# Attention probabilities turned over by a product with a diagonal of reciprocals, and two reordered weight streams

### What does this kernel compute?

```python
scores = scale * q @ k.T + bias            # kept: n_global=8 first keys, n_local=96 last keys
a = exp(scores - max); a = a / (sum(a) + 1e-9); x = a @ v
for e in range(4):
    out += p[:, e:e+1] * (relu(x @ w1[e]) @ w2[e])
a = out @ w1;  b = out @ w2;  y = ((a * b) @ w3) @ w_out
```

### What was edited?

Four things. POOL no longer scales the probabilities (2 x 256 or 2 x 128 columns a unit); it builds two 128x128 diagonal matrices with the reciprocals (2 x 128 columns), and PE multiplies each tile of probabilities with the diagonal as an ordinary float32 matmul in place of the transpose. The diagonals have two buffers, so POOL waits for the turn-over of the unit two before. In the second batch's first expert the fourth `up` piece is loaded and split ahead of the four `out` pieces, as in the first batch. At the start, the low part of fold tile 1 moves from POOL to DVE, and ACT and DVE split all of w_out's pieces before other work (DVE's bias tables come later). PE no longer waits for four staged banks before the first scores, but for the two it writes.

```diff
     def gpsimd(self, pool, c):
-                w, r = self.width(u), u % 2 * 2
+                r = u % 2 * 2
                 pool.wait_ge(self.inverted, u // 2 + 1)
-                probs = self.pr[u % NS][:, 0:2 * w].rearrange("p (h k) -> p h k", h=2)
-                scale = self.rden[u // 2 % (NS // 2)][:, r:r + 2].rearrange("p (h k) -> p h k", k=1).to_broadcast([P, 2, w])
-                self.nc.gpsimd.tensor_tensor(probs, probs, scale, ALU.mult).then_inc(self.normed, 1)
+                if u >= 2:
+                    pool.wait_ge(self.turned, u - 1)
+                ident = self.setup.ident[:, :].rearrange("p (h k) -> p h k", h=1).to_broadcast([P, 2, P])
+                scale = self.rden[u // 2 % (NS // 2)][:, r:r + 2].rearrange("p (h k) -> p h k", k=1).to_broadcast([P, 2, P])
+                self.nc.gpsimd.tensor_tensor(self.diag[u % 2][:, :].rearrange("p (h k) -> p h k", h=2), ident, scale,
+                                             ALU.mult).then_inc(self.spread, 1)
...
     def turn_over(self, pe, u):
-        pe.wait_ge(self.normed, u + 1)
+        pe.wait_ge(self.spread, u + 1)
...
-            last = self.nc.tensor.transpose(self.ps_t[u % 2][:, cols], self.pr[u % NS][:, cols],
-                                            self.setup.ident[:, :])
+            cols, head = slice(m * P, (m + 1) * P), m // tiles
+            last = self.nc.tensor.matmul(self.ps_t[u % 2][:, cols], self.pr[u % NS][:, cols],
+                                         self.diag[u % 2][:, head * P:(head + 1) * P], start=True, stop=True)
...
     def pieces():
-                if n:
+                if e:
                     order += [("out", n), ("out", n + 1), ("up", g + 3), ("out", n + 2), ("out", n + 3)]
                 else:
-                    order += [("up", 3), ("out", 0), ("out", 1), ("out", 2), ("out", 3)]
+                    order += [("up", g + 3)] + [("out", n + j) for j in range(4)]
...
     def expert_gpsimd(self, pool, n):   # and expert_scalar likewise
-        if n:
+        if e:
             self.out_low(pool, "out", 4 * n)
...
     def scalar(self, act):              # Fold
-        for j in range(1, self.WIDE):
+        self.high_tile(act, 1)
+        for g in range(2, 6):
+            self.high_wo(act, g)
+        self.high_tile(act, 2)
+        for g in range(6, KF):
+            self.high_wo(act, g)
+        for j in range(3, self.WIDE + 1):
             self.high_tile(act, j)
-            for g in (2 * j, 2 * j + 1):
-                self.high_wo(act, g)
-        self.high_tile(act, self.WIDE)
...
         def _(pool):
-            for j in range(1, fold.WIDE + 2):
-                fold.low_tile(pool, j)
+            for j in range(2, fold.WIDE + 2):
+                fold.low_tile(pool, nc.gpsimd, j)
...
         def _(dve):
             fold.low_wo(dve, 1)
+            fold.low_tile(dve, nc.vector, 1)
+            for g in range(2, 6):
+                fold.low_wo(dve, g)
             setup.bias_cells(dve)
-            fold.low_wo(dve, 2)
             setup.bias_local(dve)
-            fold.low_wo(dve, 3)
+            for g in range(6, KF):
+                fold.low_wo(dve, g)
             setup.bias_kept(dve)
-            for g in range(4, KF):
-                fold.low_wo(dve, g)
-                for h in (2 * g - 8, 2 * g - 7):
-                    setup.bias_of(dve, h)
+            for h in range(H):
+                setup.bias_of(dve, h)
...
         def _(pe):
-                pe.wait_ge(fold.staged, fold.WIDE)
                 for c in turns:
+                    if c < -1:
+                        pe.wait_ge(fold.staged, 2 * (c + 4))
                     windows.tensor(pe, c)
```

More of the change, by code:

```diff
@@ L146, in load_tile @@
     def load_tile(self, sp, j):
[L147 to L150, removed]
+        self.wait_low(sp, j - self.WIDE)
         sp.dma_start(self.mt_raw[j % 4][:, :], self.m3t[j]).then_inc(self.mt_loaded[j % 4], 16)
@@ L198, in low_wo, with low_tile, wait_low @@
                                 ALU.subtract).then_inc(self.wo_lo, 1)
[L200 to L203, removed]
+    def low_tile(self, eng, on, j):
+        eng.wait_ge(self.mt_hi, j)
+        on.tensor_tensor(self.mt_l[j % 2][:, :], self.mt_raw[j % 4][:, :], self.mt_h[j % 2][:, :].bitcast(F32),
+                         ALU.subtract).then_inc(self.mt_lo if j > 1 else self.first_lo, 1)
+    def wait_low(self, eng, j):
+        if j < 2:
+            eng.wait_ge(self.first_lo, 2 + j)
+        else:
+            eng.wait_ge(self.mt_lo, j - 1)
     def step(self, f, g, j, col):
@@ L220, in first_half @@
             else:
-                pe.wait_ge(self.mt_lo, j)
+                self.wait_low(pe, j)
             pe.wait_ge(self.wo_lo, g + 1)
@@ L232, in later_step @@
         if g == 0:
-            pe.wait_ge(self.mt_lo, f)
+            self.wait_low(pe, f)
             if f > self.WIDE:
@@ L419, in __init__ @@
         self.pt = [sb(f"pt{s}", [P, 2 * WIN]) for s in range(2)]
+        self.diag = [at_high(nc, f"diag{s}", [P, 2 * P]) for s in range(2)]
         self.ps_s, self.ps_t, self.ps_o = bank[0:4], bank[4:6], bank[6]
@@ L427, in __init__ @@
         self.inverted = sem("inverted")
-        self.normed = sem("normed")
+        self.spread = sem("spread")
         self.turned = sem("turned")
@@ L557, in turn_over @@
     def turn_over(self, pe, u):
-        pe.wait_ge(self.normed, u + 1)
+        pe.wait_ge(self.spread, u + 1)
         if u >= 2:
             pe.wait_ge(self.odd_copied if u % 2 else self.even_copied, u // 2)
-        for m in range(2 * self.width(u) // P):
-            cols = slice(m * P, (m + 1) * P)
-            last = self.nc.tensor.transpose(self.ps_t[u % 2][:, cols], self.pr[u % NS][:, cols],
-                                            self.setup.ident[:, :])
+        tiles = self.width(u) // P
+        for m in range(2 * tiles):
+            cols, head = slice(m * P, (m + 1) * P), m // tiles
+            last = self.nc.tensor.matmul(self.ps_t[u % 2][:, cols], self.pr[u % NS][:, cols],
+                                         self.diag[u % 2][:, head * P:(head + 1) * P], start=True, stop=True)
         last.then_inc(self.turned, 1)
@@ L1329, in expert_scalar @@
                 self.group_high(act, i0 + g - 1)
-            if g < 3 and n:
+            if g < 3 and e:
                 self.out_high(act, "out", 4 * n + g)
@@ L1338, in expert_scalar @@
                 self.up_high(act, i0 + 3)
-            if g == 2 and n:
+            if g == 2 and e:
                 self.out_high(act, "out", 4 * n + 3)
-            if g > 1 and n == 0:
-                self.out_high(act, "out", 2 * g - 4)
-                self.out_high(act, "out", 2 * g - 3)
+            if g > 1 and e == 0:
+                self.out_high(act, "out", 4 * n + 2 * g - 4)
+                self.out_high(act, "out", 4 * n + 2 * g - 3)
         self.group_high(act, i0 + 3)
@@ L1779, in _ @@
                     if c in (0, FOLD_TURNS + 2):
-                        fold.low_tile(pool, KF - 2 + c // FOLD_TURNS)
+                        fold.low_tile(pool, nc.gpsimd, KF - 2 + c // FOLD_TURNS)
                     if c in (-1, 5, 9):
```

### What did one profiled run look like?

One profiled execution on the slowest core, in us unless ns is written; L12 is line 12 of the kernel. 1 busy time (PEld: TensorE's weight loads), 2 busy tenths in 40 slices (PEclk: granted clock), 3 DMA queues, 4 the chain that ended last, 5 costly groups with the idle time before them and its releaser, 6 DMA issues.

```text
span 844.2 us, 12911 instructions
## 1 busy us (share of the span) xinstructions
PE 815.5 (97%) x4798; PEld 764.2 (91%) x4798; DVE 402.2 (48%) x901; ACT 325.4 (39%) x627; POOL 550.0 (65%) x467
## 2 busy tenths in 40 slices
PE   7999987999999999999999998999999999999998
PEld 6767655999999999999998897999999999999987
DVE  6666664621633633635666244136246246266520
ACT  3567774431521522523343353224224224224411
POOL 3578899477665664665786777836836836938920
PEclk9999999999999999999999998999999999999999
DMA  8743561221411411310143223123123123101202
GB/s 331 274 149 128 174 203 56 78 106 50 143 32 54 136 44 49 126 50 26 31 144 117 84 94 125 50 69 100 51 69 100 51 69 101 50 26 50 83 20 76
DMA packets 25363, 79.59 MB, mean 94 GB/s; under 512 B 3264, under 2 KB 4560, under 8 KB 25296
## 3 DMA queue, kind: packets, MB, share of 16 engines
q1 hardware_dynamic: 21200, 70.68, 24.6%
q10 hardware_dynamic: 4032, 8.00, 2.8%
q0 software_dynamic: 64, 0.03, 0.1%
HBM read 71.85 MB, written 6.84 MB: 93 GB/s over the span
## 4 chain that ended last, share of the span: by engine, by line
PE 73%; POOL 13%; DVE 5%; issue 3%; ACT 3%; DMA 2%; SPq 0%; ACTq 0%; DVEq 0%; POOLq 0%
PE bank L50 23%; PE bank L51 23%; PE bank L52 23%; POOL pr L462 3%; POOL al L992 2%; POOL al L1002 2%; PE bank L553 1%; PE bank L563 1%; POOL a_sum L960 1%; ACT ah L978 1%; POOL a_sum L958 1%; POOL a_sum L967 1%; POOL raw L965 1%; PE bank L580 1%; DVE pt L540 1%
## 5 line engine op out<-in xcount | busy, mean ns | idle before, releaser
L50 PE MATMUL bank<-bh,ah 128*128 128x384 f32 x672 | 227.4, 338 | 8.6 <-ACT parts L1287 2.5
L52 PE MATMUL bank<-bh,al 128*128 128x384 f32 x672 | 226.0, 336 | 0.0
L51 PE MATMUL bank<-bl,ah 128*128 128x384 f32 x672 | 225.8, 336 | 0.0
L50 PE MATMUL bank<-hh,w2h 128*128 128x384 f32 x512 | 171.0, 334 | 0.0
L51 PE MATMUL bank<-hl,w2h 128*128 128x384 f32 x512 | 171.0, 334 | 0.0
L52 PE MATMUL bank<-hh,w2l 128*128 128x384 f32 x512 | 171.0, 334 | 0.0
L992 POOL TENSOR_TENSOR al<-a_sum,ah 128x768 fp32r<-128x768 f32 x48 | 88.7, 1848 | 99.5 <-ACT ah L978 99.5
L1015 POOL TENSOR_TENSOR w2l<-raw,w2h 128x1024 fp32r<-128x1024 f32 x40 | 95.9, 2405 | 82.1 <-ACT w2h L1010 81.5
L50 PEld LDWEIGHTS bank<-bh,ah 128*128 128x128 f32 x672 | 127.1, 189 | 13.5 <-issue 5.4
L51 PEld LDWEIGHTS bank<-bl,ah 128*128 128x128 f32 x672 | 127.0, 189 | 0.1
L52 PEld LDWEIGHTS bank<-bh,al 128*128 128x128 f32 x672 | 127.0, 189 | 0.0
(11 more groups left out here) (110 smaller groups left out, 1185.4 us busy)
## 6 DMA issues: line engine op xcount, KB each, us to landing
raw<-weights SPq DMA_DIRECT2D x80, 512.0 KB, 3.5
k<-k SPq DMA_DIRECT2D x8, 704.0 KB, 7.1
v<-v SPq DMA_DIRECT2D x8, 704.0 KB, 4.7
raw<-folded SPq DMA_DIRECT2D x8, 512.0 KB, 3.8
fold_mt_raw<-m3t SPq DMA_DIRECT2D x7, 512.0 KB, 8.3
q<-q SPq DMA_DIRECT2D x8, 384.0 KB, 5.5
out<-rows ACTq DMA_DIRECT2D x11, 256.0 KB, 2.0
gate<-gates ACTq DMA_DIRECT2D x7, 384.0 KB, 3.8
```

The costliest lines, as they stand in the source:

```text
L50: nc.tensor.matmul(out, wh, xh, start=start, stop=False, skip_group_check=adds_on)
L51: nc.tensor.matmul(out, wh, xl, start=False, stop=False, skip_group_check=adds_on)
L52: return nc.tensor.matmul(out, wl, xh, start=False, stop=stop, skip_group_check=adds_on)
```

### How long did it take before?

| What | Value |
|---|---|
| median of 3 runs | 850.9 us (847.15 to 851.63) |
| profiled execution, its time / its span | 846.21 us / 844.2 us |
| PE, DVE, ACT, POOL busy over the span | 97%, 48%, 39%, 65% |
| 36 to 120 us (attention): PE / POOL busy | 78.42 / 69.34 of 84 us |
| 120 to 143 us (attention, no fold steps): PE / POOL busy | 17.30 / 21.40 of 23 us |
| 501 to 530 us (second batch, first expert): PE busy, granted clock | 23.77 of 29 us, 0.88 |
| 515 to 520 us: granted clock | 0.69 |

### What did the forecast say?

In attention PE was taken as nearly the limit while fold steps fill its turns, in the last turns a loop of POOL, PE and DVE. Terms of +9, -2.5 and -7.5 us summed to -1 us: predicted 850 us, range 841 to 860.

### Did it help?

New time over old: 0.9943, so faster.

The changed kernel takes 843.72 us, the median of 9 runs (842.99 to 844.26). The kernel before took 847.97 us in the 9 runs taken beside it (846.20 to 851.63). The ratio is 0.9943, with a 95% interval of 0.9927 to 0.9960: 0.6% faster, 4.25 us between the medians.

A forecast was written before the change was run, and what follows sets the result against it.

The forecast's parts named there:

- the sum's three terms: Whole kernel: attention +9 us, start -2.5 us, second batch's first expert -7.5 us, together -1 us.
- The likeliest case: Whole kernel: no change worth the name, net -1 us, within 0.5%; chance 0.36.
- the 842 us of a rival: Attention: diagonal product costs PE hardly more than the transpose, kernel near 842 us; chance of over 0.5% faster 0.35.
- Attention, forecast +9 us: Attention: about 176 tiles add 20 us of PE work, partly filling PE's waits; +9 us, 4 to 13 possible.
- The other rival: Attention: doubled matmuls fall whole on PE's path, +17 us; with the gap half closed 862 us; chance of slower 0.29.
- The start, forecast -2.5 us: Start: DVE's bias work no longer precedes w_out's splits, so PE's waits of 0.99 and 1.75 us go; -2.5 us.
- The second batch, forecast -7.5 us: Second batch's first expert: fourth up piece split about 7 us sooner, both PE gaps and most slow clock go; -7.5 us.

### Why was the prediction right, term by term?

**The outcome.** The kernel became 4.25 us faster (0.6%): 14.5 us won by the two reorderings, as the kernel with both of them and the old attention showed (833.8 us against 848.3 us), and 9.9 us given back by the product with diagonals (843.7 us). Forecast were 850 us with a range of 841 to 860, from 850.9 us, and a net of -1 us; the time lies in the range, and the sum's three terms each had the right sign. Of the 6.3 us between 850 and 843.7 us, 2.9 us are the kernel before, whose median beside the changed kernel was 847.97 us and not 850.9 us; the other 3.3 us come mostly from the start, which gave twice its forecast. The likeliest case, no change worth the name, came out as a small gain just beyond the bound of 0.5%. The time is also near the 842 us of a rival, but not by its mechanism, a cheap product: the product with diagonals cost about the forecast 9 us.

**Attention, forecast +9 us: right, by two sizes that missed in opposite directions.** The prediction counted a second instruction of 115 ns for each of 176 tiles, 20 us, less the waits of PE that it would fill: 6.0 us for POOL and some 4 us for the copies out of PSUM. A plain float32 product of a 128x128 tile is indeed two PE instructions where the transpose is one. They stand 118 ns apart, so a tile takes 0.24 us where a transpose took 0.12 us. The 115 ns were the warm-up's 230 ns halved, as if these stood at 1.2 GHz; the trace gives the warm-up a granted clock of 1.00, so the halving rested on no row, and it is the 118 ns that bear it out. With transposes in place of the products in the changed kernel, and so without the division, the kernel took 827.2 us: the second instruction of 176 tiles costs 16.5 us. Against that stands what POOL's shorter operation gives, 6.6 us when PE only transposes. In the trace PE was busy with the products 17.2 us longer than with the transposes (45.8 against 28.6 us). The waits for POOL went from 6.0 to 0.9 us, as forecast, but those for the copies only from 4.4 to 3.5 us. Some 3 us less work than counted and some 3 us less of it hidden: the stage grew by 10.2 us, and that these two offset each other was luck. The Trainium skill, "FP8 and Floating Point Precision", section "TensorE Precision Notes", gives true float32 as four passes through the array. The trace shows two records a product, 0.24 us together, and can't show passes; as an estimate from that page and the clock's upper level, four passes of 128 columns at 2.4 GHz are 0.21 us.

**The rivals of that term.** That the product might cost hardly more than the transpose, since a unit's product with v takes the same 0.66 us with eight instructions, fell: those matmuls have weights of 128*64 in their row and the diagonal product's have 128*128, and the measured 118 ns an instruction settles the price of the latter. That the width makes the difference wasn't tried by itself. The other rival, that attention might cost 17 us because none of the added work is hidden, fell too, but not by much: 16.5 us is what the second instruction costs once POOL is no longer waited for, and in the change itself, where the waits for POOL went, the diagonals cost 8.4 to 9.9 us.

**The start, forecast -2.5 us: right in sign, half the size.** The stage became 4.7 us shorter in the trace, and the start's reordering alone gave 5.4 us (842.9 us against 848.3 us). The term took two of three waits from the rows, 0.99 and 1.75 us, and left out a third of 0.71 us; and it read the idle time, which begins only where the last matmul's recorded duration ends, so each stop was some 0.15 us longer between the starts. It also left out PE's 0.32 us for the staged banks just before the first scores, which is gone too; the loosened wait, the fourth part of the change, wasn't tried by itself. And it named only one cause, DVE's bias tables ahead of w_out's splits. With DVE's old order put back the gain was lost and more (840.0 us, first scores 7.3 us later than the 29.5 us of its base), but moving the low part of one fold tile back to POOL alone made the first scores 2.5 us later: DVE and POOL hold each other up, and a DVE subtraction of 0.69 us took 2.40 us beside POOL's. The same contention has two outcomes in the old start: PE's first scores came at 34.45 us in the profiled execution of the kernel before, and at 37.76 us in a kernel with the same start, where POOL's subtraction lasted 6.76 us behind a train of DVE operations and PE waited 2.5 us for it. The kernel before had nine times from 846.2 to 851.6 us, the changed one 843.0 to 844.3 us; the kernel with the old start and the new weights' order had two of 837.6 and 837.8 us and two of 841.2 and 842.4 us, and the trace with the late start is that of the 841.2 us. That this contention makes the spread, and the difference between the medians (4.25 us) and the profiled executions (2.7 us), fits these numbers but wasn't tried by itself.

**The second batch, forecast -7.5 us: right.** The stage became 8.2 us shorter, and the weights' order alone gave 8.8 us (839.5 us). Both stops of PE, 2.50 and 2.47 us, are gone, one of 0.38 us is left. The rest is the clock: behind the stops, matmuls of 384 columns started 0.32 us apart instead of 0.173 us, with the granted clock at 0.69 of full from 515 to 520 us; after the change it is 1.00 in this stage. PE's timeline before and after:

```profile
516.09 0.53 PE L50 MATMUL bank<-bh,ah 128*128 128x384 f32 x1
516.41 0.53 PE L51 MATMUL bank<-bl,ah 128*128 128x384 f32 x1
```

```profile
516.28 0.33 PE L50 MATMUL bank<-bh,ah 128*128 128x384 f32 x1
516.45 0.33 PE L51 MATMUL bank<-bl,ah 128*128 128x384 f32 x1
```

The Trainium skill, "TensorE: Matmul & The Clock Gate", section "Part 1: The HAM clock gate (the 'warmup' mystery)", gives 1.2 GHz for an idle array and 2.4 GHz for a busy one; the trace agrees, since 0.32 us is 384 columns at 1.2 GHz and 0.173 us near 384 at 2.4 GHz. The reason given was incomplete: it blamed POOL for splitting two out pieces ahead of the up piece, and expected that piece some 7 us sooner. It was split 7.0 us sooner, but only 3.6 us of that came with POOL's order; the rest came with the load, for which POOL had waited 3.40 us in the kernel before. With POOL's order alone changed and the loads left as they were, the kernel became slower (854.0 us beside 849.85 us for the kernel before), because the out pieces then held their two buffers until 4.7 us behind the up piece, the next load came late, and PE stood 6.06 us. The gain of 8.8 us came with loads, ACT and POOL in one order, as the diff changed them; the loads' or ACT's order alone was not tried.

### What carries over to other kernels?

Before moving work from a vector engine to TensorE, count its instructions in a row that has the same form: a plain float32 product cost twice a transpose's instructions, and although PE's waits for POOL sank from 6.0 to 0.9 us, the kernel became slower by 8.4 to 9.9 us. Where an engine's latency is the trouble, look first for an engine that is idle at that moment: scaling one of two units on DVE, in one instruction that starts together with POOL's, gave 5.4 us where the diagonals cost 9.9 us, and 828.4 us is the time to beat; the same scaling in two tensor_scalar instructions took 861.9 us. In a ring of buffers (the weights' three) change the order of loads and of all their readers together, and in an in-order queue look at what stands ahead of the step that you want sooner.

### What did the hardware show that was not expected?

- DVE and POOL held each other up by whole instructions, and a train of DVE operations without a gap kept POOL out for longer than one of them: a POOL subtraction of 2.4 us lasted 6.76 us behind DVE's operations that ended 4.6 us after its start. The other way round a DVE operation of 0.42 us lasted 2.62 us.
- In five traces with DVE's old order POOL's subtraction is recorded as starting first, 0.07 us ahead in the two where DVE waited and 0.04 us ahead in the three where POOL did; the first scores of the two kernels shown differ by 3.3 us.
- TensorE's granted clock fell to 0.83 in a stretch of attention in which PE stopped for up to 1.8 us at a time, without a long pause anywhere.
